# A three-stage kernel on one core: the first x block split in attention tiles 15 to 19, and the first network's first four products in tiles 20 to 23

## The edit

The four rounded chunks of x are written one to a tile in tiles 15 to 18, and the low parts in tiles 18 and 19. TensorE's h products 0 to 3 stand in tiles 20 to 23, and none stands behind the attention. Tile 20 holds both the scores of tile 23 and product 0. ScalarE's work on tile 21's end moves into the part where h is read, and VectorE ends both last softmax tiles before its first work on h.

```diff
--- before.py
+++ after.py
@@ -82,7 +82,8 @@
 LN2 = 0.6931471805599453
 Q_ONE = 1.0 + 1e-6
 SM_EPS = 1e-9
-X_LO_AT = (19, 21)
+X_HI_AT = (15, 16, 17, 18)
+X_LO_AT = (18, 19)
 
 UNITS = JS
 PRODUCTS = 7
@@ -495,7 +496,7 @@
 
         def x_lo_odd(c):
 
-            pool.wait_ge(turned, 1 + TURNED * 2 * B)
+            pool.wait_ge(turned, 1 + TURNED * (2 * B - 1) + PAIRS)
             pool.wait_ge(x_hi_ready, c + 1)
             pool.tensor_tensor(out=in_tiles(x_lo[:, c, :]), in0=x0[:, :, c, :], in1=in_tiles(f32(x_hi[:, c, :])),
                                op=ALU.subtract).then_inc(sh.x_lo_pool, 1)
@@ -604,10 +605,9 @@
         for n in range(*FOLD_TURNS[JS]):
             copy_turned(0, n // TURNED, n % TURNED)
 
-        def x_his(cs):
-
-            for c in cs:
-                nc.scalar.activation(in_tiles(x_hi[:, c, :]), x0[:, :, c, :], ACT.Copy).then_inc(x_hi_ready, 1)
+        def x_hi_chunk(c):
+
+            nc.scalar.activation(in_tiles(x_hi[:, c, :]), x0[:, :, c, :], ACT.Copy).then_inc(x_hi_ready, 1)
 
         def tile_step(b, pos, last=False, keep=False):
             copy_pT(b, pos)
@@ -625,18 +625,17 @@
                     copy_turned(b + 1, pos // 3, c)
             if not keep:
                 store_x(b, pos)
-            if last and pos == 0:
+            if TPB * b + pos in X_HI_AT:
                 act.wait_ge(xt_ready, 1 + AHEAD)
                 act.wait_ge(turned, 1 + TURNED * (2 * B - 1))
-            if last and pos < 2:
-                x_his(range(2 * pos, 2 * pos + 2))
+                x_hi_chunk(X_HI_AT.index(TPB * b + pos))
 
         for b in range(B - 1):
             for pos in range(TPB):
                 tile_step(b, pos, keep=TPB * b + pos < KEPT)
-        for pos in range(TPB - 2):
+        for pos in range(TPB - 3):
             tile_step(B - 1, pos, last=True)
-        tail.copy_pT, tail.copy_xT, tail.store_x = copy_pT, copy_xT, store_x
+        tail.copy_pT, tail.copy_xT, tail.store_x, tail.exp = copy_pT, copy_xT, store_x, exp
 
     @block.vector
     def _(dve):
@@ -740,15 +739,15 @@
 
         def x_los(c):
 
-            dve.wait_ge(turned, 1 + TURNED * 2 * B)
+            dve.wait_ge(turned, 1 + TURNED * (2 * B - 1) + PAIRS)
             dve.wait_ge(x_hi_ready, c + 1)
             nc.vector.tensor_tensor(out=in_tiles(x_lo[:, c, :]), in0=x0[:, :, c, :], in1=in_tiles(f32(x_hi[:, c, :])),
                                     op=ALU.subtract).then_inc(sh.x_lo_dve, 1)
 
         for t in range(1, TILES - 2):
             tile_step(t // TPB, t % TPB)
-            if t in (TILES - 5, TILES - 4):
-                x_los(2 * (t - TILES + 5))
+            if t in X_LO_AT:
+                x_los(2 * X_LO_AT.index(t))
             if t == TPB:
                 coefficients()
         tail.softmax, tail.p_transposed = tile_step, p_transposed
@@ -841,14 +840,14 @@
             if not last or pos < 3:
                 pe.wait_ge(centred, TPB * b + pos + 2)
                 scores(*after(b, pos, 3))
-            elif pos == 3:
+            if last and pos == 2:
                 pe.wait_ge(turned_copied, 1 + TURNED * 2 * B)
                 pe.wait_ge(raw_split, pieces_of(0))
                 h_product(nc, pe, sh, slot_a, bank[7], 0, 0)
-            else:
-                pe.wait_ge(centred, TILES)
-                pe.wait_ge(raw_split, pieces_of(pos - 3))
-                h_product(nc, pe, sh, slot_a, bank[pos - 3], 0, pos - 3)
+            if last and pos >= 3:
+                pe.wait_ge(centred, TILES - (1 if pos == 3 else 0))
+                pe.wait_ge(raw_split, pieces_of(pos - 2))
+                h_product(nc, pe, sh, slot_a, bank[pos - 2], 0, pos - 2)
             for n in turns[1:2]:
                 turn(*n)
             pv(b, pos)
@@ -1314,7 +1313,11 @@
             nc.scalar.activation(sh.parts(weights, m, w)[0], sh.raw[:, w, :], ACT.Copy).then_inc(rest_hi_ready, 1)
 
         act.wait_ge(sh.coef_ready, 2)
+        tail.copy_pT(B - 1, TPB - 3)
+        tail.exp(B - 1, TPB - 1)
         start_h(0, 0, first=True)
+        tail.copy_xT(B - 1, TPB - 3)
+        tail.store_x(B - 1, TPB - 3)
         tail.copy_pT(B - 1, TPB - 2)
         ln_exp(0, 0)
         start_h(0, 1, first=True)
@@ -1501,8 +1504,8 @@
             make_g_lo(i, m)
 
         tail.softmax(B - 1, TPB - 2)
+        tail.softmax(B - 1, TPB - 1, more=False)
         make_s(0, 0)
-        tail.softmax(B - 1, TPB - 1, more=False)
         make_p(0, 0, first=True)
         step(0, 0)
         dve.wait_ge(tail.p_transposed, 2 * TILES)
@@ -1709,7 +1712,6 @@
                                             start=i == 0 and n == 0, stop=i == JS - 1 and n == 2)
             last.then_inc(t2_done, 1)
 
-        start_h(0, 3)
         pe.wait_ge(tail.pT_ready, 2 * TILES)
         pe.wait_ge(tail.xt_ready, TILES + 1)
         finish_g(0, 0, first=True)
```

## The program it belongs to

```python
# attention: q, k, v are (4, 8, 768, 64), chunks of 32 queries, 16 keys of left and 8 of right context, 8 memory keys
for c in range(nc):
    k_full = concat([mem_k, k[:, :, l_start:r_end]]); v_full = concat([mem_v, v[:, :, l_start:r_end]])
    a = softmax(q_c @ k_full.T / sqrt(64))
    out[:, :, c_start:c_end] = a @ v_full
x = out.transpose(0, 2, 1, 3).reshape(3072, 512)
# first network, d_ff 2048
h = x @ w_in
P = a[0] + a[1]*h + a[2]*h*h + a[3]*h*h*h
Q = 1 + |b[0]|*|h| + |b[1]|*h*h
x = (P / (Q + 1e-6)) @ w_out
# second network, d_ff 1024
return ((x @ w1) * (x @ w2)) @ w3 @ w_out2
```

## Where the time went without the edit

| | value |
|---|---|
| median of 3 runs | 1060.68 us (1059.91 to 1064.69) |
| the profiled execution, its own time | 1060.89 us |
| its span in the profile | 1059.1 us |
| TensorE busy | 1043.5 us, 99% of the span |
| VectorE busy | 794.3 us, 75% |
| ScalarE busy | 598.2 us, 56% |
| GpSimd busy | 196.8 us, 19% |
| mean granted TensorE clock | 0.998 |
| share of TensorE in the chain that ended last | 96% |

### Profiler output for the unedited kernel

One profiled execution on the slowest core, in us unless ns is written; L12 is line 12 of the kernel. 1 busy time (PEld: TensorE's weight loads), 2 busy tenths in 40 slices (PEclk: granted clock), 3 DMA queues, 4 the chain that ended last, 5 costly groups with the idle time before them and its releaser, 6 DMA issues.

```text
span 1059.1 us, 16736 instructions
## 1 busy us (share of the span) xinstructions
PE 1043.5 (99%) x6148; PEld 863.0 (81%) x6148; DVE 794.3 (75%) x1169; ACT 598.2 (56%) x985; POOL 196.8 (19%) x196
## 2 busy tenths in 40 slices
PE   7999998999999999999999999999999999999998
PEld 6878877888888888888888888888888888888887
DVE  4159988989989988998998998986664655736660
ACT  4357777877877877877787787832123111411111
POOL 3603332221122121312321202200012001200000
PEclk9999999999999999999999999999999999999999
DMA  9979976111111411231141040154552346423412
GB/s 289 251 170 232 245 206 217 60 44 47 74 55 45 134 62 57 60 114 64 52 141 45 35 184 1 55 194 189 201 206 100 139 145 240 159 103 139 147 63 80
DMA packets 132270, 133.52 MB, mean 126 GB/s; under 512 B 91516, under 2 KB 111996, under 8 KB 126844
## 3 DMA queue, kind: packets, MB, share of 16 engines
q1 hardware_dynamic: 130492, 129.72, 37.8%
q10 hardware_dynamic: 1728, 3.15, 0.8%
HBM read 98.24 MB, written 34.60 MB: 125 GB/s over the span
## 4 chain that ended last, share of the span: by engine, by line
PE 96%; ACT 1%; issue 1%; DVE 1%; DMA 1%; ACTq 0%; SPq 0%; DVEq 0%
PE banks L1612 25%; PE banks L262 24%; PE banks L1672 22%; PE banks L1708 6%; PE banks L1690 6%; PE banks L772 4%; PE banks L791 3%; PE banks L832 2%; PE banks L819 2%; PE banks L810 2%; PE banks L761 1%; PE banks L803 1%; DMA w_raw<-in_moe_w 1%; ACT xt_sb L578 0%; ACT pT L562 0%
## 5 line engine op out<-in xcount | busy, mean ns | idle before, releaser
L262 PE MATMUL banks<-x_hi,weights 128*128 128x512 f32 x768 | 251.8, 390 | 0.0
L1612 PE MATMUL banks<-g_hi,weights 128*128 128x512 f32 x768 | 251.1, 389 | 0.0
L1672 PE MATMUL banks<-weights,ring 128*128 128x512 f32 x1008 | 232.2, 389 | 0.0
L1672 PEld LDWEIGHTS banks<-weights,ring 128*128 128x128 f32 x1008 | 189.3, 188 | 39.2
L1612 PEld LDWEIGHTS banks<-g_hi,weights 128*128 128x128 f32 x768 | 144.2, 188 | 30.0
L262 PEld LDWEIGHTS banks<-x_hi,weights 128*128 128x128 f32 x768 | 144.3, 188 | 29.8
L262 PE MATMUL banks<-x_lo,weights 128*128 128x512 f32 x384 | 149.5, 389 | 0.0
L1612 PE MATMUL banks<-g_lo,weights 128*128 128x512 f32 x384 | 149.5, 389 | 0.0
L1537 DVE TENSOR_TENSOR a<-a,banks 128x512 f32<-128x512 f32 x84 | 57.7, 687 | 63.2 <-PE banks L1672 62.4
L1460 DVE SCALAR_TENSOR_TENSOR sq<-sq,bcoef,habs 128x512 f32<-128x512 f32 x96 | 77.2, 804 | 36.0 <-ACT sq L1274 35.4
L1537 DVE TENSOR_TENSOR b<-b,banks 128x512 f32<-128x512 f32 x84 | 57.5, 685 | 61.8 <-PE banks L1672 61.8
(11 more groups left out here) (119 smaller groups left out, 1585.9 us busy)
## 6 DMA issues: line engine op xcount, KB each, us to landing
ring<-second_mlp_products_dram SPq DMA_DIRECT2D x24, 1792.0 KB, 7.2
v_sb<-in_v SPq DMA_DIRECT2D x44, 160.0 KB
qk_sb<-in_q SPq DMA_DIRECT2D x24, 256.0 KB, 3.7
x_transposed_dram<-y_sb SPq DMA_DIRECT2D x6, 1024.0 KB, 7.1
x_raw<-x_transposed_dram SPq DMA_DIRECT2D x5, 1024.0 KB, 6.4
w_raw<-in_moe_w SPq DMA_DIRECT2D x8, 512.0 KB, 5.3
raw_w<-in_moe_w_in SPq DMA_DIRECT2D x16, 256.0 KB, 3.3
raw_w<-in_moe_w_out SPq DMA_DIRECT2D x16, 256.0 KB, 3.2
```

The lines of the kernel that those rows point to most:

```text
L262: last = nc.tensor.matmul(to[:, :], slot[:, m, a, cols], x[:, c, :], start=c == 0 and n == 0, stop=c == KC - 1 and n == 2)
L1612: last = nc.tensor.matmul(bank[4 + c][:, :], slot[:, m, a, cols], g[:, m % G_BUFS, :], start=m == 0 and n == 0, stop=m == SLOTS - 1 and n ...
L1672: last = nc.tensor.matmul(to[:, :], w[:, c, a, RING_OF[n], :], x[:, c, :], start=c == 0 and i == 0, stop=c == 1 and i == 2)
```

## Measured

New time over old: 0.9979, so close to no change.

| | before | changed |
|---|---|---|
| median | 1061.68 us (22 runs) | 1059.61 us (22 runs, 1058.36 to 1061.12) |
| ratio | | 0.9979, 95% interval 0.9973 to 0.9985 |
| profiled execution, its own time | 1060.89 us | 1058.76 us |
| its span | 1059.1 us | 1057.0 us |
| TensorE busy | 1043.5 us | 1042.1 us |

A forecast was written before the change was run, and what follows sets the result against it. TensorE was taken to bound the kernel nearly everywhere. 4.97 us of idle and 0.8 us of slow clock, less 1 us on ScalarE, 0.5 us of waits and about 1 us of remaining idle, gave 3.3 us: 1057.4 us, range 1055.4 to 1060.4.

The forecast's parts named there:

- 4.97 us of TensorE's idle time between 150 and 180 us were to be won: Around the attention's end, TensorE's idle time of 1.85 + 2.63 + 0.49 = 4.97 us was counted as gain.
- A slow clock was to give back 0.8 us: TensorE's granted clock of 0.83 between 160 and 170 us: 0.8 us counted as gain in the sum.
- The bound: Between 160 and 170 us, the granted clock of 0.83 stretches TensorE's work by at most about 1.2 us.
- Product 0 was to fill TensorE in tile 20: In tile 20, where only attention work stood, h product 0 fills TensorE; no separate size given.
- ScalarE's four chunks were to cost 1 us in tiles 15 to 18: Each chunk puts about half a microsecond ahead of the next tile's copy on ScalarE; 1 us in all for TensorE.
- About 1 us of idle was to stay in tiles 19 and 20: In tiles 19 and 20, about 1 us of TensorE's idle time stays, taken off the gain.
- Tile 21 was to start some 4 us sooner: VectorE's waits for rounded x chunks, 3.16 us, go, and tile 21 can start some 4 us sooner.
- The failed step: At the first g product, its low part comes at about 182 us, as TensorE does; 0.5 us waits in first slots.
- the costs, 2.5 us in the forecast: Taken off the gain: 1 us on ScalarE, 0.5 us of waits, about 1 us of idle in tiles 19 and 20.

## Looking back

### Why the time fell inside the forecast range, and which step of the prediction failed

The main cause of the measured 2.07 us is the new place of the x parts, the rounded and low parts of the first x block, now written in tiles 15 to 19. Before, VectorE stood 1.96 and 1.20 us for rounded chunks that ScalarE wrote late; so TensorE stood 1.97 us ahead of tile 20, and its clock fell there. With the x parts moved alone, and the four h products left in tiles 21 to 23 and behind the attention, the kernel took 1057.55 us beside 1061.96 us before (ratio 0.9952), and 1058.63 us beside 1061.63 us on another chip (0.9971). With only the four h products moved, into tiles 20 to 23, it took 1061.59 us beside 1061.96 us (0.9997), which is no gain.

Point by point:

- **4.97 us of TensorE's idle time between 150 and 180 us were to be won.** It went there (1.97 us are left in that stretch), but came back elsewhere. From tile 15 to the first g product TensorE idled 5.24 us before and 4.55 us after: 0.69 us of gain.
- **A slow clock was to give back 0.8 us, and its cost was put at 1.2 us at most.** It gave 1.49 us: the transposes, the mask products and the scores of tile 20 went from 1.94, 0.85 and 1.16 us to 1.08, 0.49 and 0.89 us. This is the larger part of the 2.16 us by which the way from tile 15 to the first g product became shorter (47.55 to 45.39 us). The bound fits the 7.37 us of busy time between 160 and 170 us, slowed by the mean clock of 0.83; but such a mean does not say how much of the slow part fell on work: from 162 to 164 us TensorE was busy all the time at a granted clock of 0.50.
- **Product 0 was to fill TensorE in tile 20.** It did, but this brought nothing: from the start of tile 20 to the end of the attention TensorE's idle time went from 1.54 us to none, and 1.63 us came back ahead of the first g product. With the x parts moved alone, and no product in tile 20, 1.55 us of idle stay in tiles 20 to 23 and none ahead of the g product.
- **ScalarE's four chunks were to cost 1 us in tiles 15 to 18.** Tiles 15 to 17 cost 0.83 us more. With the chunks written by GpSimd they took 13.40 us again, against 13.42 us before and 14.25 us with the change.
- **About 1 us of idle was to stay in tiles 19 and 20.** From the start of tile 18 to that of tile 20 it is 1.97 us (3.44 us before), in waits of 0.84 and 0.67 us for ScalarE's copies and 0.46 us for VectorE.
- **Tile 21 was to start some 4 us sooner.** Counted from tile 15, its probabilities are ready 2.5 us sooner (26.8 against 29.3 us). Its transposes start only 0.2 us sooner, as product 0 now stands ahead of them.
- **The failed step: VectorE and ScalarE were to bring the low part of g as TensorE gets there, with 0.5 us of waits in the first slots.** The low part was in time, at 181.18 us, 0.2 us behind the end of the attention. TensorE waited 1.64 us all the same, for ScalarE's copy of the last attention result out of the bank that the g product writes. Product 3, behind the attention, had covered this copy before; moved into tile 23, it covers nothing. The prediction followed the chain of data and left out the bank. With the wait moved ahead of the third chunk of the g product, where that bank is first written, 0.35 us of waiting were left there, the first g product came 1.32 us sooner after tile 15, and the kernel took 1057.43 us beside 1061.96 us before (0.9955).

So the costs, 2.5 us in the forecast, were 4.4 us (0.8 us in tiles 15 to 17, 1.97 us of idle that stays, 1.64 us of wait), and the clock gave 0.7 us more than counted. That is why the gain was about 2.1 us and not 3.3 us. The direction was right because the x parts were; that the time came out inside the range is in part luck, as the two errors had opposite signs. The time itself, 1059.61 us, is 2.2 us over the forecast of 1057.4 us: 1.2 us of that are the smaller gain, and 1.0 us that the forecast started from 1060.68 us, the median of three runs, where 22 runs gave 1061.68 us.

The wait for the bank also brings the low clock back in a part of the executions. Of the 22 runs of the changed kernel 12 have a mean granted clock of 0.998, with a median of 1059.98 us, and 10 have 1.000, with 1058.90 us. In a trace of the first kind the first g product takes 4.58 us, in one of the second 2.99 us. With the wait moved behind the second chunk all six runs had 1.000, and with the x parts alone 13 of 14.

What stays open:

- The x parts alone were 2.1 us faster than the whole change on different chips and 1.1 us on the same chip, so the cost of moving the products is known to about 1 us.
- The traced execution of the kernel before took 1060.89 us and that of the x parts alone 1058.56 us, 2.3 us apart, while the medians beside each other are 4.4 and 3.0 us apart. The kernel before has mean clocks of 0.995 to 0.998 in 42 runs, so its other executions may lose more to the clock; no trace shows where.
- At about 716 us TensorE waits for weights of the second network (0.3 us with the change, 0.9 and 1.0 us with the x parts alone, none before). With the products moved alone, which gained nothing, it waits 1.1 us there too, so a sooner start of the networks alone does not explain it; that load was not varied.

### What to carry to other kernels

Work that stands between two stages may be what hides a copy out of a shared bank. Before it is moved into a gap, list every wait of the instruction that then comes first, the one for the buffer's release too, and find each releaser in its own engine's order. When a kernel's idle time shrinks, look at the length of each remaining wait and not at the sum alone: behind one wait of 1.65 us the g product took up to 1.6 us longer through the clock, while with 1.55 us in four pieces of 0.22 to 0.59 us the mean clock was 1.000 in 13 of 14 runs. Whether the length of the single wait alone decides was not tested.

### What the runs showed of the hardware

- One idle stretch of 1.64 us ahead of the first g product left the clock at 1.00 in one trace of the changed kernel, and one of 1.65 us at the same place was followed by matmuls of 0.63 us instead of 0.39 us in another. After 1.97 us ahead of tile 20 it fell in the profile before and, a little later, in the one with only the products moved; after 1.84 us ahead of tile 19 it fell in the one with the rounded chunks on GpSimd. It does not fall each time: with only the products moved one of twelve runs had a mean clock of 1.000.
- VectorE and GpSimd hold each other up, and this decided one experiment. The Trainium skill, page "SBUF — State Buffer", section "Who interferes with whom", says that a VectorE operation with two inputs in SBUF contends with a GpSimd instruction that reads SBUF, that one in a two-port mode contends with GpSimd too, and that whoever issues first then has the shared port pair for its whole instruction while the other blocks. The traces agree that the two hold each other up. In the changed kernel VectorE's product of two SBUF tiles took 1.87 us beside GpSimd and ended after it, 0.96 us elsewhere, while its operation on a PSUM bank at 161.74 us kept its 0.95 us beside GpSimd:

```profile
170.98 1.28 POOL L222 TENSOR_TENSOR weights<-raw_w,weights 128x512 fp32r<-128x512 f32 x1
171.20 1.87 DVE L703 TENSOR_TENSOR probs<-probs,rsums 128x768 f32<-128x768 f32 x1
...
161.29 1.27 POOL L222 TENSOR_TENSOR weights<-raw_w,weights 128x512 fp32r<-128x512 f32 x1
161.74 0.95 DVE L683 TENSOR_TENSOR probs<-banks,neg_max 128x768 f32<-128x768 f32 x1
```

The other way round, in the kernel before GpSimd's product took 1.82 us, and 1.27 us elsewhere, beside VectorE's low part, which kept its 0.69 us though its record starts 0.01 us later:

```profile
162.73 1.82 POOL L221 TENSOR_TENSOR weights<-raw_w,weights 128x512 fp32r<-128x512 f32 x1
```

VectorE's operation on eight sums has one input only; the traces show its 0.75 and 1.00 us beside GpSimd, against 0.16 us elsewhere, and not whether it was in a two-port mode. GpSimd is idle for most of this kernel, and still the rounded chunks moved to it, which brought both low parts of GpSimd together, made two operations of tile 19's softmax on VectorE 0.25 and 0.78 us longer than with the change (1.00 against 0.75 us, 1.74 against 0.96 us). They are on TensorE's path, and tile 18 took 5.49 us against 4.17 us. That ate the 0.83 us that ScalarE was relieved of.
